# Token places and row numbers of twelve tiles on GpSimd, VectorE's routing in shorter pieces

**Trace summary.** The page is one execution under the profiler, slowest core; times in us unless marked ns, Lnnn a source line. Parts: engine busy times, 40 slices in busy tenths (PEclk is TensorE's granted clock), DMA queues, the critical chain, the costliest instruction groups (busy, mean ns, idle before and its releaser), DMA issues.

```text
span 1029.0 us, 15236 instructions
## 1 busy us (share of the span) xinstructions
PE 994.8 (97%) x6386; PEld 886.6 (86%) x6386; DVE 441.5 (43%) x872; ACT 339.6 (33%) x618; POOL 258.6 (25%) x158
## 2 busy tenths in 40 slices
PE   4999798989999999999999999999999999999998
PEld 3887688889999999999999998888888888888887
DVE  6899977222222222222222236534444344344332
ACT  6676534112122222222112215333333333333322
POOL 1004734300770704225070723201102011010000
PEclk9999999999999999999999999999999999999999
DMA  9998652511441332413141242201101011010000
GB/s 349 395 419 321 228 187 109 192 74 54 169 164 59 111 111 71 152 51 122 51 173 51 85 134 71 62 1 62 31 31 47 16 54 39 7 55 1 32 1 31
DMA packets 33484, 112.53 MB, mean 109 GB/s; under 512 B 4352, under 2 KB 17792, under 8 KB 28672
## 3 DMA queue, kind: packets, MB, share of 16 engines
q0 software_dynamic: 10032, 60.56, 16.6%
q1 hardware_dynamic: 23376, 50.91, 13.9%
HBM read 76.86 MB, written 34.60 MB: 108 GB/s over the span
## 4 chain that ended last, share of the span: by engine, by line
PE 89%; DVE 8%; issue 2%; ACT 1%; DMA 0%; SPq 0%; DVEq 0%; ACTq 0%
PE bank L1075 21%; PE bank L1100 19%; PE bank L1125 19%; PE bank L1137 19%; PE bank L1057 2%; DVE ft L1281 2%; PE bank L964 1%; DVE am L1325 1%; PE bank L1096 1%; PE bank L1095 1%; PE bank L1015 1%; PE bank L973 1%; PE bank L1112 1%; DVE qk L1298 1%; DVE qk L1293 1%
## 5 line engine op out<-in xcount | busy, mean ns | idle before, releaser
L1522 DVE SCALAR_TENSOR_TENSOR g_lo<-bank,g_hi 128x384 fp32r<-128x384 f32 x128 | 71.4, 557 | 324.5 <-ACT g_hi L731 318.2
L1100 PE MATMUL bank<-slots,g_hi 128*128 128x384 f32 x768 | 196.1, 336 | 0.0
L1137 PE MATMUL bank<-g_hi,slots 128*128 128x512 f32 x576 | 192.7, 389 | 0.0
L731 ACT ACTIVATE g_hi<-bank 128x448 fp32r<-128x448 f32 (+1 forms) x128 | 66.4, 519 | 358.9 <-PE bank L1096 195.4
L1075 PE MATMUL bank<-dx_hi,slots 128*128 128x448 f32 (+1 forms) x768 | 172.3, 359 | 1.2 <-issue 1.2
L1125 PE MATMUL bank<-dx_hi,slots 128*128 128x512 f32 x576 | 148.5, 393 | 0.6 <-DVE dx_lo L1731 0.6
L1075 PEld LDWEIGHTS bank<-dx_hi,slots 128*128 128x128 f32 x768 | 136.5, 189 | 7.4 <-issue 1.3
L1100 PEld LDWEIGHTS bank<-slots,g_hi 128*128 128x128 f32 x768 | 139.6, 188 | 2.2
L1100 PE MATMUL bank<-slots,g_lo 128*128 128x384 f32 x384 | 128.9, 336 | 0.0
L1137 PEld LDWEIGHTS bank<-g_hi,slots 128*128 128x128 f32 x576 | 108.1, 188 | 22.5
L1125 PEld LDWEIGHTS bank<-dx_hi,slots 128*128 128x128 f32 x576 | 106.5, 188 | 22.1 <-issue 0.8
(11 more groups left out here) (142 smaller groups left out, 1107.1 us busy)
## 6 DMA issues: line engine op xcount, KB each, us to landing
raw_w<-w_all POOLq DMA_DIRECT2D x20, 1536.0 KB, 6.7
qk<-qk_t SPq DMA_DIRECT2D x11, 1024.0 KB, 9.7
expert_rows<-raw_w POOLq DMA_DIRECT2D x6, 1536.0 KB, 10.8
xg<-expert_rows SPq DMA_DIRECT2D x16, 576.0 KB, 4.2
expert_outs<-d_out SPq DMA_DIRECT2D x48, 192.0 KB, 2.1
vt<-v_pad SPq DMA_DIRECT2D x12, 512.0 KB, 11.7
ft<-f_t SPq DMA_DIRECT2D x11, 512.0 KB, 7.4
out<-d_out SPq DMA_DIRECT2D x18, 256.0 KB, 2.1
```

The lines of the kernel that those rows point to most:

```text
L731: nc.scalar.activation(g_hi[:, s % 2, 0:n], pDH[s % 2][:, 0:n], ACT.Relu).then_inc(m_hhi, 1)
L1100: done = mm(pD[j][:, 0:D], g_part[:, s % 2, first:first + P], w_part, start=c == 0 and q == 0, stop=c == FK - 1 and q == 2)
L1137: done = mm(pD[j][:, :], slots[:, at:at + P], g_part[:, s % 2, :], start=c == 0 and n == 0, stop=c == FC - 1 and n == 2)
L1522: done = vec.scalar_tensor_tensor(g_lo[:, s % 2, 0:whole], pDH[s % 2][:, 0:whole], 0.0, g_hi[:, s % 2, 0:whole].bitcast(F32), ALU.max, ALU ...
```

**Old kernel.**

- time, 3 runs: 1032.41 us (1031.32 to 1033.49)
- profiled execution: 1030.7 us, span 1029.0 us
- TensorE busy in the span: 994.8 us (97%)
- VectorE, ScalarE, GpSimd busy: 441.5, 339.6, 258.6 us
- busy from 80 to 120 us: TensorE 33.66, VectorE 37.16, GpSimd 25.15 of 40 us
- busy from 120 to 160 us: TensorE 36.40, VectorE 32.27, GpSimd 15.57 of 40 us
- busy from 300 to 400 us: TensorE 100.00, VectorE 26.17 of 100 us
- GpSimd, two-operand subtraction of 3072 elements: 6.82 us

**Task.**

```python
for t in range(S):
    state = f[:, :, t, :, None] * state + np.einsum('bhd,bhe->bhde', k[:, :, t], v[:, :, t])
    y[:, :, t] = np.einsum('bhd,bhde->bhe', q[:, :, t], state)
...
noisy_logits = x @ w_gate + np.log1p(np.exp(x @ w_noise)) * noise
top2 = np.argpartition(-noisy_logits, 2, axis=1)[:, :2]
...
    h = np.maximum(x[mask] @ w1[e], 0.0)
    out[mask] += top2_w[mask, k, None] * (h @ w2[e])
...
h = x @ w_in
g = h - np.tanh(h)
return (g @ w_out).astype(np.float32)
```

**Patch.** For the first two groups (12 tiles) VectorE only copies the counts out of PSUM (`pass_ranks`); GpSimd computes places and row numbers with instructions of its own, each waiting for the one before, ahead of that group's scatters. The two picks of every group are cut into pieces of four or five steps, each at a tile of its own. The third group's counts, places and rows move from tile 18 to tile 20, the second group's counts from 15 to 16. The mixing weights of the twelve tiles are made at tile 22. The waits that paced the scatters of the second group are gone, the last two clears come earlier, part of the first expert's weights is split a tile later, and the last group's rank product comes one step later in the first expert, behind another `m_h_low`.

```diff
-FIRST_AT = {7: (0,), 13: (1,), 16: (2,)}
-SECOND_AT = {8: (0,), 14: (1,), 17: (2,)}
-RANKS_AT = {10: (0,), 15: (1,), 18: (2,)}
-PLACES_AT = {10: (0,), 15: (1,), 18: (2,)}
-ROWS_AT = {11: (0,), 15: (1,), 18: (2,)}
+POOLED = 2
+FIRST_AT = {6: (0,), 12: (1,), 16: (2,)}
+FIRST_REST_AT = {7: (0,), 13: (1,), 17: (2,)}
+SECOND_AT = {8: (0,), 14: (1,), 18: (2,)}
+SECOND_REST_AT = {9: (0,), 15: (1,), 19: (2,)}
+RANKS_AT = {10: (0,), 16: (1,), 20: (2,)}
+PLACES_AT = {20: (2,)}
+ROWS_AT = {20: (2,)}
+MIX_AT = 22
-FIRST_W_LOW = {20: (0,), 21: (1,), 22: (2,), 23: (3,)}
+FIRST_W_LOW = {21: (0, 1), 22: (2,), 23: (3,)}
-PACE = {(0, 0): 12, (0, 2): 13, (0, 4): 14, (1, 0): 16, (1, 2): 17, (1, 4): 18}
-RANKS_STEP = 0
+RANKS_STEP = 1
...
+            def chain(instruction):
+                steps[0] += 1
+                instruction.then_inc(pool_step, 1)
+                pool.wait_ge(pool_step, steps[0])
+
+            def route_places(q):
+                size = GROUPS[q]
+                R = {k: by_expert(a, size) for k, a in rp.items()}
+                pool.wait_ge(ranks_kept, q + 1)
+                chain(vec.tensor_copy(R["cum"][:, :, 0], R["tot"][:, :, 0]))
+                for t in range(1, size):
+                    chain(vec.tensor_tensor(R["cum"][:, :, t], R["cum"][:, :, t - 1], R["tot"][:, :, t], ALU.add))
+                chain(vec.tensor_tensor(R["t2"], R["cum"], R["tot"], ALU.subtract))
+                chain(vec.tensor_tensor(R["pos"], R["t2"], R["a1"], ALU.add))
+                here = of_group(place, q)
+                chain(vec.tensor_tensor(here, R["pos"], over_tiles(cnt[:, :], size), ALU.add))
+                chain(vec.tensor_tensor(cnt[:, :], cnt[:, :], R["cum"][:, :, size - 1], ALU.add))
...
+            def over_all(result, of, work):
+                chain(vec.tensor_tensor(work[:, 0:4, :], of[:, 0:4, :], of[:, 4:8, :], ALU.add))
+                chain(vec.tensor_tensor(work[:, 0:2, :], work[:, 0:2, :], work[:, 2:4, :], ALU.add))
+                chain(vec.tensor_tensor(result, work[:, 0, :], work[:, 1, :], ALU.add))
+
+            def route_rows(q):
...
+                chain(vec.tensor_scalar(R["t1"], here, float(CAP), None, ALU.is_ge))
+                chain(vec.tensor_tensor(R["t2"], R["t1"], over_tiles(cst[:, C_OFF:C_OFF + E], size), ALU.mult))
+                chain(vec.tensor_tensor(R["pos"], here, over_tiles(cst[:, C_REG:C_REG + E], size), ALU.add))
+                chain(vec.tensor_tensor(R["pos"], R["pos"], R["t2"], ALU.add))
+                for onehot, at, rows in ((pick_a, "pa", row_a), (pick_b, "pb", row_b)):
+                    chain(vec.tensor_tensor(R["t1"], of_group(onehot, q), R["pos"], ALU.mult))
+                    over_all(vp[at][:, 0:size], R["t1"], R["t2"])
+                    vec.tensor_scalar(rows[:, of], vp[at][:, 0:size], float(ROWS - 1), None, ALU.min
+                                      ).then_inc(pool_rows, 1)
...
             for n in range(CLEARS):
-                pool.wait_ge(y_ps, UT * n + 1)
+                pool.wait_ge(y_ps, UT * n + 1 if n < 5 else n + 5)
...
             for q in range(LAST):
+                if q < POOLED:
+                    route_places(q)
+                    route_rows(q)
                 scatter(q, q)
...
+            def pass_ranks(q):
+                cols = E * GROUPS[q]
+                if q:
+                    dve.wait_ge(pool_step, pool_steps(q))
+                vec.tensor_copy(flat_to(rp["a1"], GROUPS[q]), pKV[:, R_A:R_A + cols])
+                vec.tensor_copy(flat_to(rp["tot"], GROUPS[q]), pKV[:, R_B:R_B + cols]).then_inc(ranks_kept, 1)
+
+            def mix_pooled():
+                of = slice(0, GROUP_AT[POOLED])
+                dve.wait_ge(exp_gap, POOLED)
+                chain(vec.tensor_scalar(w1s[:, of], exs[:, of], 1e-9, 1.0, ALU.add, ALU.add))
+                chain(vec.reciprocal(mix_a[:, of], w1s[:, of]))
+                chain(vec.tensor_tensor(mix_b[:, of], exs[:, of], mix_a[:, of], ALU.mult))
...
             route_first(LAST, LAST)
+            route_first_rest(LAST, LAST)
             m_h_low(0)
             route_second(LAST, LAST)
+            route_second_rest(LAST, LAST)
+            m_h_low(1)
             dve.wait_ge(rank_ps, 1)
             keep_ranks(LAST, LAST, pDX[0])
-            m_h_low(1)
             route_places(LAST, LAST)
             route_rows(LAST, LAST)
```

More of the change, by code:

```diff
@@ L45 @@
 LAST = len(GROUPS) - 1
-FIRST_AT = {7: (0,), 13: (1,), 16: (2,)}
-SECOND_AT = {8: (0,), 14: (1,), 17: (2,)}
-RANKS_AT = {10: (0,), 15: (1,), 18: (2,)}
-PLACES_AT = {10: (0,), 15: (1,), 18: (2,)}
-ROWS_AT = {11: (0,), 15: (1,), 18: (2,)}
+POOLED = 2
+POOL_MOST = 6
+FIRST_AT = {6: (0,), 12: (1,), 16: (2,)}
[6 more added lines that the diff above has]
+MIX_AT = 22
 FLAG_AT = 22
 FIRST_W_HIGH = {18: 0, 20: 1}
-FIRST_W_LOW = {20: (0,), 21: (1,), 22: (2,), 23: (3,)}
+FIRST_W_LOW = {21: (0, 1), 22: (2,), 23: (3,)}
 ROWS_WITHIN = 2
 EARLY = 2
-PACE = {(0, 0): 12, (0, 2): 13, (0, 4): 14, (1, 0): 16, (1, 2): 17, (1, 4): 18}
 assert GROUP_AT[-1] == NT
@@ L63 @@
 KEPT_STEPS = 17
+PICK_STEPS = 16
 EXTRA_STEPS = {0: 4, EARLY: 1}
@@ L150, in steps_before, with pool_steps @@
 def steps_before(g):
-    return g * ROUTE_STEPS + sum(EXTRA_STEPS.get(n % len(GROUPS), 0) for n in range(g))
+    return sum(PICK_STEPS if n < POOLED else ROUTE_STEPS + EXTRA_STEPS.get(n % len(GROUPS), 0) for n in range(g))
+def pool_steps(n):
+    return sum(16 + GROUPS[q] + EXTRA_STEPS.get(q, 0) for q in range(n))
 C_ID, C_RESET, C_CAUSAL, C_TRI, C_ONES = 0, P, 2 * P, 3 * P, 4 * P
@@ L270, in build @@
         ends = sb("ends", [P, NU, PAIRS, UT], stack=early)
-        rest = sb("rest", [P, 4 * TB - PAIRS * HPAD - PAIRS * NT], stack=early)
+        rp = {n: sb("rp_" + n, [P, E, POOL_MOST], stack=early) for n in ("t1", "t2", "a1", "tot", "cum", "pos")}
+        vp = {n: sb("vp_" + n, [P, POOL_MOST], stack=early) for n in ("pa", "pb")}
+        exs, w1s = sb("exs", [P, NT], stack=early), sb("w1s", [P, NT], stack=early)
+        rest = sb("rest", [P, 4 * TB - PAIRS * HPAD - PAIRS * NT - 6 * E * POOL_MOST - 2 * POOL_MOST - 2 * NT], stack=early)
         yT = sb("yT", [P, PAIRS, P], stack=early)
@@ L331, in build @@
         route_step = sem("route_step")
+        pool_step, ranks_kept, pool_rows = sem("pool_step"), sem("ranks_kept"), sem("pool_rows")
         out_hi, out_split = sem("out_hi"), sem("out_split")
@@ L366, in by_expert, with over_experts, over_tiles, by_tile @@
             return a[:, :, :].rearrange("p e t -> p (e t)")[:, 0:E * n].rearrange("p (e t) -> p e t", t=n)
+        def over_experts(col, n):
+            return col[:, 0:n].unsqueeze(1).to_broadcast([P, E, n])
+        def over_tiles(row, n):
+            return row.unsqueeze(2).to_broadcast([P, E, n])
+        def by_tile(ap):
+            return ap.rearrange("p e t -> p t e")
+        def of_group(a, q):
+            return a[:, :, GROUP_AT[q]:GROUP_AT[q + 1]]
+        def flat_to(a, n):
+            return a[:, :, :].rearrange("p e t -> p (e t)")[:, 0:E * n]
+        rev = cst[:, C_REV:C_REV + E]
         def overflowing(engine):
@@ L516, in scatter @@
             def scatter(q, n):
-                pool.wait_ge(rows_ready, 2 * n + 2)
+                if n < POOLED:
+                    pool.wait_ge(pool_rows, 2 * n + 2)
+                else:
+                    pool.wait_ge(rows_ready, 2 * (n - POOLED) + 2)
                 for t in range(GROUPS[q]):
-                    if n <= LAST and t % 2 == 0 and (q, t) in PACE:
-                        pool.wait_ge(y_ps, PACE[q, t])
+                    if n == 0 and t % 2 == 0:
+                        pool.wait_ge(y_ps, 12 + t // 2)
                     for rows in (row_a, row_b):
@@ L526, in scatter @@
                                 scattered_again if n > LAST else scattered if q <= EARLY else scattered_late, 16)
+            vec = nc.gpsimd
+            steps = [0]
+            def chain(instruction):
[14 more added lines that the diff above has]
+                chain(vec.tensor_tensor(cnt[:, :], cnt[:, :], R["cum"][:, :, size - 1], ALU.add))
+                if q == 0:
+                    late, more = R["t2"][:, E - 1, :], R["t1"][:, 0, 0:1]
+                    kept_out, count = here[:, E - 1, :], cnt[:, E - 1:E]
+                    chain(vec.tensor_scalar(late, kept_out, float(PIECES[0]), float(PIECES[1]), ALU.is_ge, ALU.mult))
+                    chain(vec.tensor_scalar(more, count, float(PIECES[0]), float(PIECES[1]), ALU.is_gt, ALU.mult))
+                    chain(vec.tensor_tensor(kept_out, kept_out, late, ALU.add))
+                    chain(vec.tensor_tensor(count, count, more, ALU.add))
@@ new lines, in over_all @@
+            def over_all(result, of, work):
[3 more added lines that the diff above has]
+            def route_rows(q):
+                size = GROUPS[q]
+                R = {k: by_expert(a, size) for k, a in rp.items()}
+                of = slice(GROUP_AT[q], GROUP_AT[q + 1])
+                here = of_group(place, q)
```

(56 more changed lines are left out.)

**Forecast.** VectorE was taken to pace attention up to about 130 us, then TensorE without gaps; -1.5 us (relief, less a wait for rows), +1 (clock), -1.7 (rank product), about -2.2, gave 1030.2 us, range 1026.0 to 1034.5.

**After the run.** The edit cost 0.96% of the run time.

| kernel | time | runs | ratio to before (95% interval) |
|---|---|---|---|
| before | 1031.87 us (1030.56 to 1033.49) | 4 | |
| changed | 1040.84 us (1039.61 to 1041.24) | 4 | 1.0096 (1.0076 to 1.0115) |

The change made the kernel 9.0 us slower; 1030.2 us with a gain had been forecast. The profiled execution of the changed kernel took 1041.03 us, its span is 1039.2 us, 10.2 us over the span before.

The account below looks back on a forecast made before the run.

Parts of the forecast that it names:

- what bounds the kernel: Up to about 130 us VectorE paces the attention tiles; from there TensorE has no gap in nearly all the span.
- the relief: About 36 instructions, 7 to 8 us, leave VectorE; attention ends 5 to 8 us earlier, at 144 to 147 us.
- the size of GpSimd's queue: GpSimd's clears, small steps and scatters before the third group's scatters: path done at about 129 us.
- VectorE's row numbers of the third group: Made at tile 20, at 131.5 to 134.5 us with the faster attention; gathered rows then arrive at 149 to 151.6.
- clears done: On GpSimd's queue, clears done at about 77.5 us instead of 89.29.
- steps of the first group: On GpSimd, 28 small steps at an estimated 0.3 us each, 8.4 us.
- its scatters: On GpSimd's queue, 16 us of scatters behind the steps of each of the first two groups.
- steps of the second group: On GpSimd, 7 us of steps, after ranks at about 105.5 us.
- The strongest way to the other side: GpSimd's dependent steps cost 0.6 us, not 0.3: chains 15 us longer, third group's scatters near 140 us, kernel about 1036 us.
- the clock behind the wait: Behind TensorE's wait of some 4 us for gathered rows, a lower clock takes perhaps 1 us.
- the later rank product: In the first expert, it takes away TensorE's 1.74 us wait for the last group's picks: -1.7 us.

**Why the prediction was wrong.**

**The main cause.** The kernel became 9.0 us slower (ratio 1.0096, 1.0076 to 1.0115) because GpSimd's small dependent steps stand in the same queue as its scatters, and that queue decides when TensorE gets the first expert's rows. The steps took 13.3 and 9.9 us; the third group's scatters began at 147.06 us instead of 127.59, although their row numbers were there at about 129.9. TensorE, done with attention at 144.7, waited 18.37 us. Three runs show it from three sides: with the second group back on VectorE the kernel took 1032.52 us beside 1031.37; with 52 steps of that size, whose results go nowhere, put on GpSimd in the kernel before and nothing else changed it took 1054.63 beside 1031.37; with the steps left out of the changed kernel it took 1026.69 beside 1031.5.

**Right: what bounds the kernel, and the relief.** The prediction said that attention would end 5 to 8 us earlier, at 144 to 147, and that this would turn into a wait for the gathered rows. It ended 7.1 us earlier, at 144.7. VectorE's row numbers of the third group, forecast for 131.5 to 134.5, were there at 129.9.

**Wrong: the size of GpSimd's queue.** This is the step that failed. The prediction had the third group's scatters possible from about 129 us by that queue and from 131.5 to 134.5 by VectorE's row numbers, a near tie, and took VectorE's side. The queue was 18 us longer, in every term:

| term | predicted | before | changed kernel |
|---|---|---|---|
| clears done | 77.5 | 89.29 | 83.85 |
| steps of the first group | 8.4 us | | 13.3 us |
| its scatters | 16 us | 18.5 us | 20.0 us |
| steps of the second group | 7 us | | 9.9 us |
| its scatters | 16 us | 18.2 us | 19.5 us |

The overruns add to 21.7 us; a wait of 3.6 us for the ranks, which the prediction had in its queue, was used up first, and 18 us stay. Two terms could have been read: the timeline of the kernel before has the 24 scatters of two groups from 90.13 to 126.8 us, 36.7 us and not 32. The forecast of 77.5 us fits the 3.54 us for which the queue stood before the last clear had landed, in the kernel before; moved up into the loads of attention, 5.3 us behind the clear before it instead of 11.9, it held the queue for 9.46 us. The steps were put at an estimated 0.3 us; what had been read of the kernel before held one long instruction of GpSimd, 6.82 us for 3072 elements, and no short one. In the changed kernel a step takes 0.48 us on average in the first chain and 0.41 in the second (13.3 us over 28, 9.9 over 24): 0.35 us with its gap as a rule, and the five of 1.1 to 2.2 us add some 3.6 us to the first chain and 1.7 to the second. The Trainium skill, page "GPSIMD Engine Reference", section 3.1, gives about 2.6 cycles an element, at the 1.2 GHz of its section 1, for this operation; for 48 elements that is an estimate of 0.10 us, while the trace's usual step of 128x48 has 0.29 us and one of 128x6 still 0.20, so a fixed part makes up most of it. The long steps lie outside either.

**What stretched the queue.** The five long steps and the eight long scatters of the first two groups all began while VectorE was in a long instruction with both inputs in SBUF (the scaling of queries and keys `qk`, the scan of the decays `ft`, the split of weights into `slots`), and went on until 0.07 to 0.15 us (steps) or 0.78 to 0.99 us (scatters) behind its end. The excess over their usual times adds to some 14 us of the queue, an estimate from these durations. So GpSimd's work was held by what VectorE went on doing, and the prediction had no such term. In the kernel with 52 steps added and VectorE's work unchanged, the six long steps show the same. This is read from the timelines: no run took these instructions of VectorE away.

The strongest way to the other side had been named: steps of 0.6 us, scatters at 140 us, 1036 us. The mechanism was this one, at steps of 0.41 to 0.48 us; the rest of the delay came from clears and scatters.

**Right in kind, too small: the clock behind the wait.** About 1 us had been set down. From the first expert's start to the branch TensorE needed 56.5 us instead of 53.2. Even a wait of 3.62 us had this price in full: 56.2 us with the second group back on VectorE.

**Missed: the later weight load.** The sum had no term for it; TensorE had been taken to have next to no gap behind attention. In the kernel before, it stands 4.03 us at the branch in the second part while the third expert's weights load. That one change alone, in the kernel before, took 1027.08 us beside 1031.37 (ratio 0.9961, 0.9942 to 0.9979), with a gap of 1.21 us. It is part of the measured change: if the two simply add, the loss without its 4.4 us would have been some 13 us.

**Mis-sized: the later rank product.** The whole wait of 1.74 us had been counted as gain. Alone it gave 1030.12 us beside 1031.5, ratio 0.9989 (0.9976 to 1.0002): a wait of 1.05 us for VectorE's next split, now behind all places and row numbers, took its place.

**What the relief was worth at all.** With GpSimd's steps left out, VectorE relieved and the load moved, the ratio was 0.9957; with the load moved alone 0.9961. So even free steps would have bought nothing that these runs can tell: the third group's numbers at tile 20 hold the gather at 149.7 us, only 2.0 us earlier than before, and half clock behind the 3.66 us of waiting takes that back. That putting this group back to tile 18 would open the gain wasn't tried.

**Open.** How much the queue would shorten if GpSimd's work stood between VectorE's long instructions wasn't tried.

**What to carry to other kernels.**

Work moved to an engine that is idle on average is added in full to whatever else that engine does in order: lay out its queue from the trace (here clears, steps, scatters, load) up to the point where the next stage takes its input, before counting what the relieved engine gains. Read terms such as 24 scatters or a clear from the queue's own start and end times under the traffic of that moment, and count in a wait of the matmul engine also the slower clock behind it. Lay VectorE's long instructions beside the steps that GpSimd is to take: here those that began during one took 1.1 to 2.2 us instead of 0.2 to 0.3. And read small changes of a wait's number in a diff as terms of their own: here one was worth 4.3 us.

**What the runs showed of the hardware.**

TensorE's granted clock fell to 0.50, its 1.2 GHz level, after waits of 3.6 to 18.4 us at the start of the experts, and the work up to the branch then took 55.6 to 56.5 us in five kernels. It took 53.2 us in the kernel before and 54.0 us with the later load alone and with the later rank product alone, all three without such a wait (the clock of the last two was 0.76 and 0.69 from 155 to 160 us, with a gap of 1.16 us in that stretch). That is 1.6 to 3.3 us more, for a wait of 3.6 us as for one of 18 us.

At a branch TensorE's gap was 4.03 us while a 3 MB load held 95.8% of the DMA engines' time, with the instruction queues' packets (0.02 and 0.01 MB) in the same window, and 1.21 us with the load moved. The Trainium skill, page "Runtime: NRT & Kernel Launch", section "Instruction fetch mechanics", says that an engine refills its instruction memory by DMA in 16 KiB blocks, fetches ahead only in sequence, and has to fetch the target page of a branch beyond its window before it goes on; the 0.02 MB packet fits that. In the trace of the kernel before this packet set out at 206.42 us, 1.5 us into the gap; with the load moved it set out at 205.15 and was there before the gap began at 206.77. That the code's fetch is what the load delays is the reading that fits, and the 1.21 us that stay aren't explained by it; the runs vary only the load.

The last clear held the queue for 3.54 us when issued at 85.21 us and for 9.46 us when issued at 73.86 us, among the loads of attention and 5.3 us behind the clear before it: the DMA engines moved 220 GB/s from 85 to 89 us in the one case, 410 and 421 GB/s from 74 to 84 us in the other.

A GpSimd instruction that begins while VectorE is in a long one with both inputs in SBUF goes on until that one has ended: all fifteen steps over 1 us, in the changed kernel, in the one with the second group back on VectorE and in the one with 52 steps added, ended 0.07 to 0.15 us behind it, and the eight scatters over 1.2 us of the changed kernel 0.78 to 0.99 us behind it. Behind attention, with VectorE idle, eight scatters took 0.96 us each.
